# First gate scan, gate opening and first inward half of layer two moved in a fused mLSTM and two-layer kernel

## What was changed

It has two parts and an addition to the memory plan.

In the first group, DVE's scan of chunk 2 (`scan_gates(2, 0)`) moves from ahead of the group's steps to step 1, behind the first low part. ACT opens chunk 1's output gate (a sigmoid, with its table load) at step 1 and not at step 0, and rounds unit 3 at step 1, not 0.

In the last group of layer one, the input of layer two's group 0 is transposed after step 4 (it was after step 6), straight from `x2` and from a small copy `x2_first` with the last 64 features twice, which the first `keep` writes; DVE's `gather` of it falls away. Its high and low parts go to buffers of their own, `early_hi` and `early_lo`. The first inward half of layer two, `in_of(0, 0)`, runs ahead of the last two outward tiles of layer one. The other inward half follows them, behind the transposes for group 1. ACT's last `keep` of layer one moves behind the first logs; DVE clips before it copies, and the copies wait for the last outward tile (`hid` lies where `act` was).

The diff, cut to its core:

```diff
+    early_hi = place("early_hi", [P, 3, GT], F32R, act_at - 3 * GT * 4)
+    early_lo = place("early_lo", [P, 3, GT], F32R, mix_at + 2 * wi_size)
+    x2_first = place("x2_first", [P, NB, P], F32, mix_at + 2 * wi_size + 3 * GT * 4)
...
         def keep(g):
             act_.wait_ge(outs, RING + NP * (g + 1))
+            if isinstance(g, int) and g == 0:
+                for b in range(NB):
+                    act_.activation(x2_first[:, b, :].rearrange("p (n f) -> p n f", n=2),
+                                    acc[b][:, 2 * P:DM].unsqueeze(1).to_broadcast([P, 2, REM]),
+                                    ACT.Copy).then_inc(act_link, 1)
...
-                if c is not None and k == 0:
+                if c is not None and k == (1 if splits else 0):
                     output_gate(c)
...
-                if k == NP - 1:
+                if c is not None and k == NP - 1:
                     next_high(c, 1)
+                if c is None and k == 5:
+                    for b in range(NB):
+                        x_high(y2_turned, score, b, b + 1, y2_high, early_hi)
...
                 split_high(act_, 13)
-            keep(g)
+            else:
+                keep(g)
...
-        steps(0, 1, 2, ((3, 0), (4, 1), (5, 2), (6, 3), (7, 4)))
+        steps(0, 1, 2, ((3, 1), (4, 1), (5, 2), (6, 3), (7, 4)))
...
+            if first:
+                keep(G - 1)
             for p in range(PU):
                 act_.wait_ge(soft2, PU * j + p + 1)
                 act_.activation(soft[:, p, :], soft[:, p, :], ACT.Tanh).then_inc(tanh2, 1)
...
         split_low(dve, 1)
-        scan_gates(2, 0)
...
                 if first and k == 1:
                     low_part(dve, g, 0)
+                    scan_gates(n, 0)
                 residue(g, k)
                 if c is None:
-                    if k == 5:
-                        dve.wait_ge(kept, 2)
-                        gather(0, True)
-                    if k < NP - 1:
-                        low_part(dve, g, k)
-                    else:
-                        x_low(score, 0, y2_high, 1, x2_ready)
-                        low_part(dve, g, k)
-                        x_low(score, 1, y2_high, 2, x2_ready)
+                    if k == 6:
+                        for b in range(NB):
+                            x_low(score, b, y2_high, b + 1, x2_ready, early_hi, early_lo)
+                    low_part(dve, g, k)
...
-        dve.wait_ge(kept, 1 + G)
+        gather(1)
         clips(0, True)
-        gather(1, False)
+        dve.wait_ge(outs, RING + NP * G)
+        for p in range(PU):
+            copy_out(p)
...
+        def turn_first():
+
+            pe.wait_ge(kept, 2)
+            for b in range(NB):
+                for t in range(2):
+                    pe.transpose(score[b][:, t * P:(t + 1) * P], x2[:, b, t * P:(t + 1) * P], ident[:, :])
+                pe.transpose(score[b][:, 2 * P:3 * P], x2_first[:, b, :], ident[:, :]).then_inc(y2_turned, 1)
...
             for k in range(NP + LAG):
+                if c is None and k == NP:
+                    in_of(0, 0, True)
...
-                if c is None and k == 6:
-                    turn_x2(0, score)
+                if c is None and k == 4:
+                    turn_first()
...
-        in_of(0, 0, True)
+        pe.wait_ge(residues, H_BANKS + NP * G)
+        turn_x2(1)
         in_of(0, 1)
-        turn_x2(1)
+        pe.wait_ge(kept, 1 + G)
         out_unit(0, 0, 0, True)
```

More of the change, by code:

```diff
@@ L116, in build @@
     wi2_raw = place("wi2_raw", [P, 3, DF], F32, mix_at + wi_size)
+    early_hi = place("early_hi", [P, 3, GT], F32R, act_at - 3 * GT * 4)
+    early_lo = place("early_lo", [P, 3, GT], F32R, mix_at + 2 * wi_size)
+    x2_first = place("x2_first", [P, NB, P], F32, mix_at + 2 * wi_size + 3 * GT * 4)
+    assert 2 * G * DM + 3 * GT <= (SLOTS - 2) * 3 * 512
+    assert mix_end <= mix_at + 2 * wi_size + 3 * GT * 4 <= nc.sbuf_usable_end - NB * P * 4
     assert mix_at + 2 * wi_size <= nc.sbuf_usable_end, (mix_at + 2 * wi_size, nc.sbuf_usable_end)
@@ L500, in weights_of, with x_high @@
             act_.activation(d, d, ACT.Exp).then_inc(weights, 1)
-        def x_high(turned, src, b, n, sem_out):
+        def x_high(turned, src, b, n, sem_out, to=x_hi):
             act_.wait_ge(turned, n)
-            act_.activation(x_hi[:, 0:2, b * L:(b + 1) * L], src[b][:, 0:2 * P].rearrange("p (t n) -> p t n", t=2),
+            act_.activation(to[:, 0:2, b * L:(b + 1) * L], src[b][:, 0:2 * P].rearrange("p (t n) -> p t n", t=2),
                             ACT.Copy).then_inc(act_link, 1)
-            act_.activation(x_hi[:, 2, b * L:(b + 1) * L], src[b][:, 2 * P:3 * P], ACT.Copy,
+            act_.activation(to[:, 2, b * L:(b + 1) * L], src[b][:, 2 * P:3 * P], ACT.Copy,
                             scale=low_half[:, 0:1]).then_inc(sem_out, 1)
@@ L529, in next_high @@
         def next_high(c, b):
-            if c is None:
-                x_high(y2_turned, score, b, b + 1, y2_high)
-            else:
-                x_high(y_turned, score, b, 2 * c + b + 1, y_high)
+            x_high(y_turned, score, b, 2 * c + b + 1, y_high)
         def steps(g, c, n, splits=()):
@@ L609, in exps, with logs_and_tanhs @@
                 act_.activation(soft[:, p, :], hidden2[p][:, :], ACT.Exp).then_inc(exps2, 1)
-        def logs_and_tanhs(j):
+        def logs_and_tanhs(j, first=False):
             for p in range(PU):
@@ L633, in _ @@
         exps(0, True)
-        logs_and_tanhs(0)
+        logs_and_tanhs(0, True)
         highs_of(0, 0, True)
@@ L814, in update_state, with x_low @@
             last.then_inc(state_ready, 1)
-        def x_low(src, b, highs_sem, n, sem_out):
+        def x_low(src, b, highs_sem, n, sem_out, high=x_hi, low=x_lo):
             dve.wait_ge(highs_sem, n)
-            dve.tensor_tensor(x_lo[:, :, b * L:(b + 1) * L], src[b][:, 0:3 * P].rearrange("p (t n) -> p t n", t=3),
-                              x_hi[:, :, b * L:(b + 1) * L], ALU.subtract).then_inc(sem_out, 1)
+            dve.tensor_tensor(low[:, :, b * L:(b + 1) * L], src[b][:, 0:3 * P].rearrange("p (t n) -> p t n", t=3),
+                              high[:, :, b * L:(b + 1) * L], ALU.subtract).then_inc(sem_out, 1)
         def residue(g, p):
@@ L826, in residue, with gather @@
                               ALU.subtract).then_inc(residues, 1)
-        def gather(g, first):
-            if not first:
-                dve.wait_ge(y2_turned, 2 * g)
+        def gather(g):
+            dve.wait_ge(y2_turned, 2 * g)
             for b in range(NB):
@@ L947, in _, with copy_out @@
         steps(G - 1, None, None)
+        def copy_out(p):
+            dve.wait_ge(in2_done, p + 1)
+            dve.wait_ge(exps2, p + 1)
+            dve.tensor_copy(hid[:, p, :], hidden2[p][:, :]).then_inc(copied2, 1)
         def clip(j, p, first):
@@ L956, in clip @@
                 dve.wait_ge(low2, n + 1 - PU)
-            dve.tensor_copy(hid[:, p, :], hidden2[p][:, :]).then_inc(copied2, 1)
+                dve.tensor_copy(hid[:, p, :], hidden2[p][:, :]).then_inc(copied2, 1)
             dve.tensor_scalar(soft[:, p, :], soft[:, p, :], EXP20, None, ALU.min).then_inc(clipped2, 1)
@@ L986, in _ @@
         with dve.Fori(1, G - 1) as g:
-            gather(g + 1, False)
+            gather(g + 1)
             clips(2 * g + 1)
@@ L1083, in turn_y, with project_in @@
             turn(acc if first else score, b, y_turned)
-        def project_in(dst, j, whi, wlo):
+        def project_in(dst, j, whi, wlo, x_hi=x_hi, x_lo=x_lo):
             f = slice(j * P, (j + 1) * P)
@@ L1178, in attend, with turn_x2, in_of @@
                     spread_carry(n)
-        def turn_x2(g, dst=turn2):
-            pe.wait_ge(y2_ready, 4 * g + 4)
+        def turn_x2(g):
+            pe.wait_ge(y2_ready, 4 * g)
             for b in range(NB):
-                turn(dst, b, y2_turned)
+                turn(turn2, b, y2_turned)
+        def turn_first():
[4 more added lines that the diff above has]
+                pe.transpose(score[b][:, 2 * P:3 * P], x2_first[:, b, :], ident[:, :]).then_inc(y2_turned, 1)
+        def in_of(g, half, first=False):
+            pe.wait_ge(x2_ready, 2 * g + 2)
+            high, low = (early_hi, early_lo) if isinstance(g, int) and g == 0 else (x_hi, x_lo)
+            for p in range(PU):
+                wait_split(pe, 8 + (half * PU + p) // 2, p % 2)
+                if not first:
+                    pe.wait_ge(copied2, PU * (2 * g + half) + p + 1 - PU)
+                for t in (2 * (half * PU + p), 2 * (half * PU + p) + 1):
+                    last = project_in(hidden2[p][:, (t % 2) * GT:(t % 2 + 1) * GT], t, wi2_hi, wi2_lo, high, low)
+                last.then_inc(in2_done, 1)
         def steps(g, c, n, first=False):
             for k in range(NP + LAG):
+                if c is None and k == NP:
+                    in_of(0, 0, True)
                 for half in range(2):
```

## What the kernel has to compute

```python
# attention, per position t (m: running maximum, C: 40x40 state, n: normaliser)
m_new = max(f_gate[t] + m, i_gate[t])
C = exp(f_gate[t] + m - m_new) * C + exp(i_gate[t] - m_new) * outer(v[t], k[t])
n = exp(f_gate[t] + m - m_new) * n + exp(i_gate[t] - m_new) * k[t]
y[t] = sigmoid(o_gate[t]) * (C @ q[t]) / max(abs(n @ q[t]), 1)
# x: 1536 tokens x 320, both layers 320 -> 2048 -> 320
h = x @ w_in;  x = (h - tanh(h)) @ w_out                       # layer one
h = x @ w_in;  out = (h * tanh(log1p(exp(min(h, 20))))) @ w_out  # layer two
```

## Where the time went without the edit

| what | value |
|---|---|
| median of 3 runs | 443.25 us (443.05 to 453.88) |
| the profiled execution, whole | 444.13 us |
| its span, first to last instruction | 442.3 us |
| PE busy | 430.2 us (97%) |
| ACT busy | 278.1 us (63%) |
| DVE busy | 274.2 us (62%) |
| POOL busy | 162.5 us (37%) |
| mean granted clock of PE | 0.996 |

### Its profile

How to read it: one execution, slowest core, us unless ns; L and a number is a source line. 1 busy time by engine, 2 the same in 40 slices (tenths; PEclk the granted TensorE clock), 3 DMA queues, 4 the chain that set the end, 5 groups by cost and what they waited for, 6 DMA issues and landing times.

```text
span 442.3 us, 9499 instructions
## 1 busy us (share of the span) xinstructions
PE 430.2 (97%) x3501; PEld 418.6 (95%) x3501; DVE 274.2 (62%) x551; ACT 278.1 (63%) x478; POOL 162.5 (37%) x130
## 2 busy tenths in 40 slices
PE   8979989999999999999999998999999999999997
PEld 5879879999999999999999998999999999999996
DVE  6875985767558575824636765767646664575460
ACT  5958436425623642552257479898798779777991
POOL 3445722321422222142209405454431452244243
PEclk9989999999999999999999999999999999999999
DMA  7992320151015014600043030000000000000001
GB/s 210 289 300 78 107 94 1 50 162 39 1 56 189 0 48 124 215 2 0 1 144 114 6 120 0 1 2 32 0 31 0 0 30 0 0 30 2 1 0 61
DMA packets 14861, 28.10 MB, mean 64 GB/s; under 512 B 1584, under 2 KB 7472, under 8 KB 14832
## 3 DMA queue, kind: packets, MB, share of 16 engines
q1 hardware_dynamic: 14444, 26.72, 19.3%
q10 hardware_dynamic: 388, 0.99, 0.8%
HBM read 25.71 MB, written 2.00 MB: 63 GB/s over the span
## 4 chain that ended last, share of the span: by engine, by line
PE 78%; DVE 8%; ACT 8%; issue 3%; POOL 1%; POOLq 1%; ACTq 0%; DVEq 0%
PE bank L1092 34%; PE bank L1100 31%; PE bank L1060 4%; PE bank L1033 2%; DVE act_lo L217 2%; PE bank L1045 2%; PE bank L1076 1%; DVE act L825 1%; ACT soft L615 1%; ACT soft L618 1%; ACT act_hi L626 1%; ACT act_hi L520 1%; ACT L618 1%; PE bank L1070 1%; PE bank L1203 1%
## 5 line engine op out<-in xcount | busy, mean ns | idle before, releaser
L1092 PE MATMUL bank<-x_lo,wi_hi 128*128 128x256 f32 x576 | 155.2, 284 | 0.0
L1100 PE MATMUL bank<-wo_hi,act_hi 128*128 128x320 f32 x384 | 120.3, 313 | 2.5 <-POOL act_lo L456 1.6
L1100 PE MATMUL bank<-wo_lo,act_hi 128*128 128x320 f32 x384 | 118.9, 310 | 0.0
L1100 PE MATMUL bank<-wo_hi,act_lo 128*128 128x320 f32 x384 | 118.8, 309 | 0.0
L1092 PE MATMUL bank<-x_hi,wi_hi 128*128 128x256 f32 x384 | 111.1, 289 | 3.3 <-DVE act L825 2.7
L1092 PEld LDWEIGHTS bank<-x_lo,wi_hi 128*128 128x128 f32 x576 | 110.7, 192 | 0.0
L1092 PE MATMUL bank<-x_hi,wi_lo 128*128 128x256 f32 x384 | 108.9, 284 | 0.0
L456 POOL TENSOR_TENSOR act_lo<-hid,act_hi 128x512 fp32r<-128x512 f32 x48 | 66.1, 1406 | 97.7 <-ACT act_hi L626 97.7
L217 POOL TENSOR_TENSOR act_lo<-act,act_hi 128x512 fp32r<-128x512 f32 x28 | 36.0, 1285 | 120.6 <-ACT act_hi L520 120.6
L1092 PEld LDWEIGHTS bank<-x_hi,wi_hi 128*128 128x128 f32 x384 | 73.7, 192 | 4.4 <-issue 2.8
L1100 PEld LDWEIGHTS bank<-wo_hi,act_hi 128*128 128x128 f32 x384 | 72.6, 189 | 4.0 <-issue 2.4
(11 more groups left out here) (109 smaller groups left out, 607.5 us busy)
## 6 DMA issues: line engine op xcount, KB each, us to landing
stage<-w_out SPq DMA_DIRECT2D x8, 640.0 KB, 6.4
decay<-neg_top_rows SPq DMA_DIRECT2D x8, 512.0 KB, 3.7
stage<-w_in SPq DMA_DIRECT2D x6, 512.0 KB, 7.2
ks<-k_t SPq DMA_DIRECT2D x12, 160.0 KB
kt<-k_tok SPq DMA_DIRECT2D x6, 320.0 KB, 5.5
out<-out_sb SPq DMA_DIRECT2D x12, 160.0 KB, 1.8
v<-v_tok SPq DMA_DIRECT2D x5, 328.0 KB, 4.9
qs<-q_t SPq DMA_DIRECT2D x10, 160.0 KB
```

What stands on the lines that cost most here:

```text
L1092: last = pe.matmul(dst, w, x, start=(n == 0), stop=(n == len(parts) - 1))
L1100: last = pe.matmul(dst[b][:, 0:DM], a[:, t], w[:, j, :], start=(first and n == 0), stop=(last_tile and n == 2))
```

## Forecast, written ahead of the run

PE was taken as the bound, busy 430.2 of the 442.3 us span. Gains of 3.2 us in the first group and 1.3 at the seam, off the median of 443.25, gave 438.7 us, range 437.0 to 441.2.

## Timing with the edit

Faster: a run takes 0.9% less time than it did.

The changed kernel takes 439.19 us (median of 5 runs, 438.19 to 439.57) against 443.05 us (median of 5 runs of the kernel before on the same chip). The ratio is 0.991, with a 95% interval of 0.990 to 0.992: about 4.0 us less (3.5 to 4.5). The prediction said 438.7 us and a gain of 4.5. The profiled execution has a span of 437.4 us, predicted 437.8.

The account below looks back on a forecast made before the run.

Parts of the forecast that it names:

- The bound and the place of the gain: Whole kernel: PE is busy 430.2 of 442.3 us, so a change pays where PE waits or its clock is low.
- That moving the scan shortens it: First group, DVE: chunk 2's scan takes 2.9 us in its new place instead of 5.5, ending at 29.5.
- The stall therefore costs 2.7 + 1.7 = 4.4 us: First group, PE: 2.7 us waiting for the residue plus 1.7 us of matmul time lost to the low clock after it.
- The price of the later gate: First group, ACT: residue 2 is done at 36.6, a microsecond before PE wants it for tile 4 at 37.6.
- The new wait and the clock: First group, PE before the sum at 44.0: nearly 2 us of wait; a clock drop priced at nothing, at most 1.7 us.
- The table load: ACT's sigmoid in the first group: the load priced at 1.28 us, not the skill's 2.66 with a drain.
- The seam: Between the layers: PE reaches layer two's outward half at 273.0 instead of 274.43, gain taken as 1.3 us, bounds 0.7 and 1.5.
- The sum: Whole kernel: 3.2 us from the first group and 1.3 from the seam, 4.5 us in all, to 438.7 us.
- part one's 3.2: First group: chunk 1's first mix starts at 39.2 instead of 42.41, gain 3.2 us.

Follow-up runs that it names:

- mix and scan both free: The change with ScalarE's old first-group order, POOL's unit 3 split held until the scan ends, and chunk 1's first mix ahead of low part 2: 437.12 us, ratio 0.9859.
- part one alone: The kernel before with only the first group's later scan, output gate and rounding of unit 3: median 440.49 against 443.07 us, ratio 0.9941.
- part two alone: The change with the first group's edits taken back, so only the seam between the layers is altered against the kernel before: ratio 0.9978.
- the filled wait: The kernel before with 12 idle matmuls put into PE's 2.66 us wait ahead of tile 2 in the first group: 443.08 against 443.07 us, ratio 1.0001.

## Review

### Why the prediction was right, point by point

- **The bound and the place of the gain.** Right. Each step of the first group came within 0.5 us: the scan's end at 29.16 (predicted 29.5), residue 1 at 29.8 (30.2), low part 2 at 36.9 (37.3), the mix at 38.84 (39.2), PE's sum at 43.63 (44.0). The new wait for the products is 1.51 us ("nearly 2").
- **That moving the scan shortens it.** Right, and shown: 5.5 us beside POOL's split, 2.5 behind it, 1.6 with POOL idle, 5.1 when unit 3 was brought beside it.
- **"The stall therefore costs 2.7 + 1.7 = 4.4 us".** Wrong as an account: the stretch from residue 0 to the mix takes 14.07 us with the low clock and 14.08 without. The low clock cost nothing there, and the stall itself was the chain's, not PE's. The sum escaped this because it took the gain from the start of the mix and used 4.4 only as a ceiling. That ceiling stands for no mechanism: with mix and scan both free the runs give 6.2 us, about 5.2 without the seam, though the intervals are too wide to call that more than 4.4.
- **The price of the later gate.** "That is the cover of the later gate" held for PE: no wait at tile 4. That ScalarE's longer tail delays the mix was there in the working too, but not what it buys, a scan without POOL's unit 3 beside it. Whether the trade was worth making is open: with ScalarE's old order the runs are level or about 1 us faster.
- **The new wait and the clock.** In the change it left the clock at 1.00. In the kernel with part one alone a like wait, 1.6 us, was followed by a mean of 0.83 over 40 to 50 us, and from the mix to PE's wait for a low part in the loop it took 24.8 us in both (38.78 to 63.58 and 38.84 to 63.65). So the drop can come, and the price of nothing was right.
- **The table load.** The sigmoid starts 34.27 us, 0.01 behind its load (32.98, 1.28 us). The drain that the Trainium skill ("ScalarE: Activation LUTs", What ACT_TABLE_LOAD costs) adds doesn't show here either.
- **The seam.** Right in its steps: ACT waited for unit 14 until 257.45 (predicted 261.0, less the 3.2 of the first group: 257.8), PE reached the outward half at 269.74 (273.0 less 3.2: 269.8). The gain was 1.1 up to the outward half and 1.3 over the span, taken as 1.3; with part two alone it is 1.1 between the spans and 0.2 more once the later mix of that execution is allowed for, and 1.0 (0.4 to 1.5) by the runs. What was off up to the outward half is the cover: 0.1 us allowed for the first copy, 0.22 of wait and 0.23 of a longer inward half came. That the chain and PE would meet exactly was too cautious, since POOL's first low part was ready about a microsecond early.
- **The sum.** 4.5 us predicted, 4.9 between the two profiled spans, 4.0 by the runs. Part one alone gave 2.6 in the runs and 3.6 between the spans. So the term that was too large is part one's 3.2. The likely reason is the execution that was profiled before: its scan took 5.5 us, in the trace of the filled wait, with the same DVE order, 4.65 (`kw` came later there, at 27.80). Counted from PE's first inward tile, the mix started after 22.8 us in the trace before, 21.9 with the filled wait and 19.5 with part one alone, so part one is worth 3.3 against the first and 2.4 against the second; the runs say 2.6 (2.0 to 3.1). Nearly half of the runs of the kernel before lie within 0.1 us of 442.8, as the execution with the filled wait does; the profiled one took 444.13. The prediction took that excess off the total and left it in the term. A term read off one execution carries its luck. This is argued from two traces, not shown.

### What to carry to other kernels

When PE stands still, follow the chain that released it further on before the wait is priced: if another engine's chain sets the pace behind it as well, filling the wait or saving the clock buys nothing. Before a clock drop is called cured, look whether it has only moved. Short DVE instructions on SBUF belong where GpSimd has nothing long to run, and a later start of GpSimd's work can cost nothing. A block of PE work that is moved up pays only if the engines that consume it can start without waiting for what it was moved past.

### What the runs showed of the hardware

I had not expected how sharply a small DVE instruction follows POOL: a running maximum over 16x128 numbers took 0.47 us alone and 1.72 us beside a weight split, a step of the mix on 128x8 numbers 0.17 and 1.20, and low part 2 (0.69 us alone) ended 0.54 to 0.56 us behind POOL's unit 4 in all eight traces that have it ahead of the mix, wherever unit 4 lay (its end goes from 37.24 to 42.18). The granted clock was less regular than the waits: it fell to half behind a wait of 2.7 us and behind one of 0.9 with the filled wait, stayed at 1.00 behind one of 1.5 in the change, and averaged 0.83 over ten microseconds behind one of 1.6 with part one alone. So the length of the last wait alone does not say whether the clock falls.
